# Attention of a fused chain: q, k and v laid out by the host in pairs of heads, highs and lows made in one operation each, the loads of the gates' sums split by pair

## The edit

The host gives q and k with a pair's two heads of 64 dimensions on 128 partitions and 576 positions along each of them (8 x 128 x 576), and v in the layout of its tile, with the pads as zeros. Each is one load of a pair. The turning of q and k on TensorE is gone, with its waits, and so are the pads' memsets. ScalarE makes the high of q in one operation of 128 x 576 out of SBUF in step 1, that of k in step 2; VectorE makes the lows in steps 2 and 3. The broadcast load of the running sums, one of 1152 KB for an iteration before, is one for each pair, with a semaphore of its own. At the start, the loads of q and k of the second pair and of the first weights wait for the first pair's sums.

```diff
-            def load(it, pl, nats, srcs, signal):
...
             def load_qk(it, pl, wait=True):
+                pair = it * 2 + pl
                 if wait:
-                    sp.wait_ge(m["qk_turned"], (it * 2 + pl - 1) * NT)
-                load(it, pl, (q_nat[pl], k_nat[pl]), (q16, k16), qk_loaded[pl])
+                    sp.wait_ge(m["qk_lo"], (pair - 1) * 2)
+                sp.dma_start(q_raw[pl][:, :], q[pair, :, :]).then_inc(qk_loaded[pl], 16)
+                sp.dma_start(k_raw[pl][:, :], k[pair, :, :]).then_inc(qk_loaded[pl], 16)
...
+                sp.dma_start(v_nat[pl][:, :, :].rearrange("p i d -> p (i d)"), v[it * 2 + pl, :, :]).then_inc(v_loaded[pl], 16)
...
+            load_v(0, 0, wait=False)
+            sp.wait_ge(cum_loaded[0], 16)
             load_qk(0, 1, wait=False)
-            load_v(0, 0, wait=False)
             load_piece(sp, w1, w2, 0, 0)
...
# scalar engine
-            act.dma_start(cum_bc[:, 0:4 * S], cum_flat[0:4 * S].partition_broadcast(P)).then_inc(m["cum_loaded"], 16)
+            for pl in range(2):
+                load_cum_pair(act, 0, pl)
+            def q_high(pair, pl):
+                own = (pair - pl) * 16
+                act.wait_ge(qk_loaded[pl], own + 32)
...
+                sc.activation(qT[pl][0][:, :], q_raw[pl][:, :], ACT.Copy, scale=SCALE).then_inc(m["qk_hi"], 1)
+            def k_high(pl):
+                sc.activation(kT[pl][0][:, :], k_raw[pl][:, :], ACT.Copy).then_inc(m["qk_hi"], 1)
...
-                for piece, i, bk, bank_mate in next_pieces(it, n):
-                    act.wait_ge(m["qk_turned"], bank_mate + 1)
-                    qk_high(piece, bk, 1 - n // NT, i)
+                following = next_pair(it, n)
+                if following is not None and n % NT == 1:
+                    q_high(*following)
+                if following is not None and n % NT == 2:
+                    k_high(following[1])
...
# vector engine
-                for piece, i, bk, bank_mate in next_pieces(it, n):
-                    qk_low(bank_mate, bk, 1 - n // NT, i)
+                following = next_pair(it, n)
+                if following is not None and n % NT == 2:
+                    q_low(*following)
+                if following is not None and n % NT == 3:
+                    k_low(*following)
...
# tensor engine
-                pe.wait_ge(m["qk_lo"], (own_piece + (NT if i == 4 and not last_piece else 0)) * 2)
+                pe.wait_ge(m["qk_lo"], it * 4 + (pl * 2 + 2))
...
-                turn_next(it, n)
```

More of the change, by code:

```diff
@@ L66, in moe_chain_kernel @@
     cum_dram = nc.dram_tensor("cum_dram", (BH, S), F32, kind="Internal").ap()
-    q16 = q.rearrange("b h s d -> (b h) s d")
-    k16 = k.rearrange("b h s d -> (b h) s d")
-    v16 = v.rearrange("b h s d -> (b h) s d")
     with ExitStack() as ctx:
@@ L108, in moe_chain_kernel @@
             cum_col = sb("cum_col", [P, NT, BH], F32, a)
-            q_nat = [sb(f"q_nat{i}", [P, NT, P], F32, a) for i in range(2)]
-            k_nat = [sb(f"k_nat{i}", [P, NT, P], F32, a) for i in range(2)]
+            q_raw = [sb(f"q_raw{i}", [P, S], F32, a) for i in range(2)]
+            k_raw = [sb(f"k_raw{i}", [P, S], F32, a) for i in range(2)]
             v_nat = [sb(f"v_nat{i}", [P, NT, P], F32, a) for i in range(2)]
@@ L174, in moe_chain_kernel @@
         half = [wide[0][:, 0:512], wide[0][:, 512:1024], wide[1][:, 0:512], wide[1][:, 512:1024]]
-        names = """consts s_loaded s_relu cum_ready cum_stored cum_loaded cumT_done cum_col_ready qk_turned
+        names = """consts s_loaded s_relu cum_ready cum_stored cumT_done cum_col_ready
             qk_hi qk_lo bias_ready scores_ready max_ready exp_done turned_act turned_dve pT_act pT_dve
@@ L188, in moe_chain_kernel @@
         m = {n: sem(n) for n in names}
+        cum_loaded = [sem(f"cum_loaded{i}") for i in range(2)]
         qk_loaded = [sem(f"qk_loaded{i}") for i in range(2)]
@@ L212, in w2_of @@
             return buf[:, W2 + ft * DM:W2 + (ft + 1) * DM]
-        FIRST_BANKS = [b_[:, 0:2 * P] for b_ in (bank[2], bank[3], half[1], half[3], bank[2])]
         cum_flat = cum_dram.rearrange("h s -> (h s)")
@@ L311, in unit, with next_pair @@
             return u // NT, u % NT
[L313 to L323, removed]
+        def next_pair(it, n):
+            if n >= PAIR_UNITS or (isinstance(it, int) and it == ITERATIONS - 1 and n // NT == 1):
+                return None
+            return it * 2 + (n // NT + 1), 1 - n // NT
         def iterations(step, lag, eng):
@@ L340, in age @@
             return u if u < PAIR_UNITS else None
-        PADS = 4 + 2 + 2 * (1 + NT)
+        PADS = 2 * (1 + NT)
         def score_parts(K):
@@ L356, in key_view, with load_cum_pair @@
             return t[0:R, 0:K].rearrange("p (a k) -> p a k", a=2) if K > 512 else t[0:R, 0:K]
+        def load_cum_pair(eng, it, pl):
+            at = it * (4 * S) + pl * (2 * S)
+            eng.dma_start(cum_bc[:, it % 2 * (4 * S) + pl * (2 * S):][:, 0:2 * S],
+                          cum_flat[at:at + 2 * S].partition_broadcast(P)).then_inc(cum_loaded[pl], 16)
         @block.sync
@@ L379, in load_v @@
                     sp.wait_ge(m["values_ready"], (it * 2 + pl - 1) * NT)
[L380 to L385, removed]
+                sp.dma_start(v_nat[pl][:, :, :].rearrange("p i d -> p (i d)"), v[it * 2 + pl, :, :]).then_inc(v_loaded[pl], 16)
             load_qk(0, 0, wait=False)
             def load_cum(it):
-                sp.dma_start(cum_bc[:, bass.ds(it % 2 * (4 * S), 4 * S)],
-                             cum_flat[bass.ds(it * (4 * S), 4 * S)].partition_broadcast(P)).then_inc(m["cum_loaded"], 16)
+                for pl in range(2):
+                    load_cum_pair(sp, it, pl)
+            load_v(0, 0, wait=False)
+            sp.wait_ge(cum_loaded[0], 16)
             load_qk(0, 1, wait=False)
-            load_v(0, 0, wait=False)
             load_piece(sp, w1, w2, 0, 0)
@@ L405, in load_iteration @@
                 sp.wait_ge(m["cum_stored"], 16)
-                sp.wait_ge(m["cum_loaded"], it * 16)
+                for pl in range(2):
+                    sp.wait_ge(cum_loaded[pl], it * 16)
                 sp.wait_ge(m["bias_ready"], (it - 1) * UNITS + 1)
@@ L564, in _ @@
                     it = half_ * 2 + odd
-                    pool.wait_ge(m["cum_loaded"], it * 16 + 16)
                     for u in range(UNITS):
@@ L568, in _ @@
                         R, K = ROWS[i], KEYS[i]
+                        if u % PAIR_UNITS == 0:
+                            pool.wait_ge(cum_loaded[pl], it * 16 + 16)
                         pool.wait_ge(m["exp_done"], it * UNITS + (u + 1))
@@ L673, in _ @@
             act.wait_ge(m["cum_stored"], 16)
-            act.dma_start(cum_bc[:, 0:4 * S], cum_flat[0:4 * S].partition_broadcast(P)).then_inc(m["cum_loaded"], 16)
+            for pl in range(2):
+                load_cum_pair(act, 0, pl)
+            def q_high(pair, pl):
+                own = (pair - pl) * 16
+                act.wait_ge(qk_loaded[pl], own + 32)
+                if not isinstance(pair, int):
+                    alone(act)
+                sc.activation(qT[pl][0][:, :], q_raw[pl][:, :], ACT.Copy, scale=SCALE).then_inc(m["qk_hi"], 1)
+            def k_high(pl):
+                sc.activation(kT[pl][0][:, :], k_raw[pl][:, :], ACT.Copy).then_inc(m["qk_hi"], 1)
+            q_high(0, 0)
+            k_high(0)
             act.wait_ge(m["cumT_done"], 1)
@@ L679, in _ @@
                           ACT.Copy).then_inc(m["cum_col_ready"], 1)
[L681 to L689, removed]
             def gather_out(it, u):
@@ L889, in _ @@
             ve.memset(valid[:, :, :], 1.0).then_inc(m["sums_cleared"], 1)
-            for nat in (*q_nat, *k_nat):
-                ve.memset(nat[64:P, 0, :], 0.0).then_inc(m["pads_zeroed"], 1)
             dve.wait_ge(m["s_loaded"], 16)
@@ L896, in _ @@
             ve.tensor_tensor_scan(cum[:, :], s_pos, s_pos, 0.0, ALU.add, ALU.max).then_inc(m["cum_ready"], 1)
-            for nat in v_nat:
-                ve.memset(nat[64:P, NT - 1, :], 0.0).then_inc(m["pads_zeroed"], 1)
             for i in range(2):
@@ L906, in _, with q_low, k_low @@
             dve.wait_ge(m["pads_zeroed"], PADS)
[L908 to L918, removed]
+            def q_low(pair, pl):
+                dve.wait_ge(m["qk_hi"], pair * 2 + 1)
+                ve.scalar_tensor_tensor(out=qT[pl][1][:, :], in0=q_raw[pl][:, :], scalar=SCALE, in1=qT[pl][0][:, :].bitcast(F32),
+                                        op0=ALU.mult, op1=ALU.subtract).then_inc(m["qk_lo"], 1)
+            def k_low(pair, pl):
+                dve.wait_ge(m["qk_hi"], pair * 2 + 2)
+                ve.tensor_tensor(kT[pl][1][:, :], k_raw[pl][:, :], kT[pl][0][:, :].bitcast(F32),
+                                 ALU.subtract).then_inc(m["qk_lo"], 1)
+            q_low(0, 0)
+            k_low(0, 0)
             x_flat = x_nat[:, :, :].rearrange("p r c -> p (r c)")
@@ L1279, in _ @@
```

(20 more changed lines are left out.)

## The program it belongs to

```python
B, H, S, D = 2, 8, 576, 64          # q, k, v: (B, H, S, D); s: (B, H, S)
scores = scale * np.matmul(q, k.transpose(0, 1, 3, 2))        # scale = 1/8
cum = np.cumsum(np.maximum(s, 0.0), axis=-1)
bias = -(cum[:, :, :, None] - cum[:, :, None, :])
scores = np.where(causal, -1e9, scores + np.minimum(bias, 0.0))
attn = np.exp(scores - max(scores)); attn = attn / (sum(attn) + 1e-9)
x = matmul(attn, v)                                           # (B, H, S, D) to (1152, 512)
# then an MoE layer with 8 experts, the best one for each row (w_gate, w1, w2),
# then an MoE layer with 4 experts, all of them, weighted by domain_probs (w1, w2)
```

## Where the time went without the edit

| | |
|---|---|
| median of 3 runs | 714.2 us (713.1 to 715.53) |
| the profiled execution | 715.01 us, its span 713.3 us |
| mean granted TensorE clock | 0.982 |
| PE, PEld busy | 674.8 us (95%), 608.6 us (85%) |
| DVE, ACT, POOL busy | 473.5 us (66%), 308.2 us (43%), 286.3 us (40%) |
| HBM read, written | 65.38 MB, 7.55 MB |

### One profiled run, no edit

The page is one execution under the profiler, slowest core; times in us unless marked ns, Lnnn a source line. Parts: engine busy times, 40 slices in busy tenths (PEclk is TensorE's granted clock), DMA queues, the critical chain, the costliest instruction groups (busy, mean ns, idle before and its releaser), DMA issues.

```text
span 713.3 us, 13087 instructions
## 1 busy us (share of the span) xinstructions
PE 674.8 (95%) x4656; PEld 608.6 (85%) x4657; DVE 473.5 (66%) x1169; ACT 308.2 (43%) x772; POOL 286.3 (40%) x279
## 2 busy tenths in 40 slices
PE   6899999978999999989699999999999999999996
PEld 5677777768999999989588899889988998899885
DVE  4677877656888888865755665566557654765474
ACT  2777777505777777623312332233223322332220
POOL 4557665443222221221805423542355235523514
PEclk9999999989999999999899999999999999999999
DMA  7826344337777778620101101210111011100003
GB/s 196 228 51 195 97 127 131 145 110 223 242 237 250 236 234 251 208 88 15 41 6 60 35 26 60 59 36 26 59 60 47 18 56 60 58 13 19 1 1 132
DMA packets 54859, 73.73 MB, mean 103 GB/s; under 512 B 33936, under 2 KB 33936, under 8 KB 54288
## 3 DMA queue, kind: packets, MB, share of 16 engines
q1 hardware_dynamic: 53040, 66.58, 31.2%
q0 software_dynamic: 1584, 5.15, 2.0%
q10 hardware_dynamic: 176, 1.22, 0.5%
HBM read 65.38 MB, written 7.55 MB: 102 GB/s over the span
## 4 chain that ended last, share of the span: by engine, by line
PE 85%; DVE 3%; POOL 3%; issue 3%; DMA 2%; SPq 2%; ACT 1%; DVEq 0%; POOLq 0%; ACTq 0%
PE wide L1561 27%; PE bank L1531 16%; PE wide L1453 6%; PE wide L1531 6%; PE bank L1439 6%; PE bank L1375 4%; PE bank L1357 4%; PE wide L1309 4%; PE wide L1455 3%; PE bank L1441 3%; PE bank L1340 2%; DMA stages<-in_moe_w 1%; PE bank L1516 1%; POOL x_slots L587 1%; PE wide L1314 1%
## 5 line engine op out<-in xcount | busy, mean ns | idle before, releaser
L1249 DVE SCALAR_TENSOR_TENSOR acc<-wide,p,acc 128x512 f32<-128x512 f32 x135 | 101.4, 751 | 72.7 <-PE wide L1561 72.7
L571 POOL TENSOR_TENSOR bias<-cum_bc,cum_col 64x64 f32<-64x64 f32 (+4 forms) x80 | 56.9, 719 | 42.9 <-ACT probs L711 35.3
L1561 PE MATMUL wide<-wr0h,hT0h 128*128 128x512 f32 x144 | 57.6, 400 | 6.1 <-DVE acc L1247 6.1
L643 POOL TENSOR_TENSOR wr1l<-stages,wr1h 128x1024 fp32r<-128x1024 f32 x8 | 19.2, 2397 | 107.5 <-ACT wr1h L786 107.5
L643 POOL TENSOR_TENSOR wr0l<-stages,wr0h 128x1024 fp32r<-128x1024 f32 x7 | 16.8, 2398 | 102.4 <-ACT wr0h L786 102.4
L1561 PE MATMUL wide<-wr0h,hT0l 128*128 128x512 f32 x144 | 57.2, 397 | 0.0
L1561 PE MATMUL wide<-wr0l,hT0h 128*128 128x512 f32 x144 | 57.0, 396 | 0.0
L1561 PE MATMUL wide<-wr1h,hT1l 128*128 128x512 f32 x144 | 56.1, 390 | 0.0
L1561 PE MATMUL wide<-wr1h,hT1h 128*128 128x512 f32 x144 | 56.1, 390 | 0.0
L1561 PE MATMUL wide<-wr1l,hT1h 128*128 128x512 f32 x144 | 56.0, 389 | 0.0
L946 DVE CUSTOM_DVE_ANT_0 bias<-wide,bias 64x64 f32<-64x64 f32 (+4 forms) x80 | 38.6, 484 | 19.7 <-POOL bias L571 11.4
(11 more groups left out here) (311 smaller groups left out, 2192.2 us busy)
## 6 DMA issues: line engine op xcount, KB each, us to landing
stages<-in_moe_w SPq DMA_DIRECT2D x96, 512.0 KB, 4.4
cum_bc<-cum_dram SPq DMA_DIRECT2D x3, 1152.0 KB, 8.2
x_rows<-x_slots SPq DMA_DIRECT2D x7, 384.0 KB, 4.2
q_nat<-in_q SPq DMA_DIRECT2D x16, 128.0 KB, 2.7
k_nat<-in_k SPq DMA_DIRECT2D x16, 128.0 KB, 4.0
v_nat<-in_v SPq DMA_DIRECT2D x16, 128.0 KB, 2.6
cum_bc<-cum_dram ACTq DMA_DIRECT2D x1, 1152.0 KB, 7.0
x_dram<-x_nat SPq DMA_DIRECT2D x1, 1024.0 KB, 6.2
```

What stands on the lines that cost most here:

```text
L571: g.tensor_tensor(bias[u % BIASES][0:R, 0:K], cum_bc[0:R, bass.ds((4 * odd + 2 * pl + hh) * S, K)], cum_col[0:R, i, bass.ds(it * 4 + (2 * ...
L643: g.tensor_tensor(wr[r % 2][1][:, W2AT:ROUND_W], stage[slot], wr[r % 2][0][:, W2AT:ROUND_W].bitcast(F32), ALU.subtract).then_inc(m["w2_lo" ...
L1249: ins = ve.scalar_tensor_tensor(out=acc[:, t, :], in0=y, scalar=p_, in1=acc[:, t, :], op0=ALU.mult, op1=ALU.add)
L1561: last = te.matmul(half[2 + n % 2], hT[r % 2][st][:, b_, t * P:(t + 1) * P], wr[r % 2][mv][:, W2AT + b_ * DM:W2AT + (b_ + 1) * DM], start= ...
```

## A guess before measuring

TensorE was taken to bound the attention; 7.3 us for turnings, 1 us for bubbles and 1 us at the start made 9.3 us off 714.2, giving 705 us, with a range of 699 to 711 us.

## Measured

Change in run time: -0.57%.

The changed kernel took 710.11 us (median of 7 runs, 707.46 to 712.25) against 714.2 us; the ratio is 0.9943, 95% interval 0.9921 to 0.9965. It is 4.1 us faster, where 9.2 us were forecast. The profiled execution took 707.46 us, with a span of 705.6 us, so it is the shortest of the seven.

What follows compares the result with a forecast made beforehand.

Steps and rivals of the forecast that it cites:

- The six turnings of tile 1's step: TensorE's stream in the attention: without them the next matmul starts 0.60 us earlier in each pair.
- The four turnings of tile 2's step: TensorE's stream in the attention: without them the next matmul starts 0.44 us earlier in each pair.
- the 7.3 us in the sum: Attention steps: ten turnings leaving TensorE's stream save 1.04 us for a pair, over seven pairs.
- 1 us for bubbles in the whole attention: Waits of turnings for earlier pieces' lows and of scores for all small pieces: 1 us saved over the attention.
- Four long operations on ScalarE and VectorE in place of twenty short ones: Attention: about as much busy time on ScalarE, a little less on VectorE, both off the path; no time counted.
- the rival by which one of them delays an exponent in each pair: Attention: a long ScalarE copy costs 0.7 us in steps; with slow clock, near 717 us; slower by over 0.3%: chance 0.04.

## Looking back

### Why the direction was right and the size was wrong

The main cause: the change moved both operands of VectorE's lows (the small remainders of q and k) into SBUF, where they collide with GpSimd's operations, and that took back more than half of what the steps could have gained. In six of the eight pairs of heads, the attention took 92.8 us before and 89.3 after, and 84.2 with another operation in the lows' places, a sum over the same 576 columns that lasts as long but has one SBUF operand (the lows themselves left out). So 8.6 us were to be had there, the change gave 3.5, and the collision cost the other 5.2. The whole kernel took 714.2 us before, 710.11 after, and 703.75 with the sum, 705.8 with no lows at all; the last two have the same steps, so the collision's price in the whole time is 4.3 to 6.4 us.

That 703.75 us lies near the 705 that had been forecast is luck. The forecast's sum was 3.1 us too high in one term and some 3 us too low in another, as the following shows.

**The six turnings of tile 1's step, 0.60 us for each pair: right in that step.** The forecast added the 0.60 us between two starts in TensorE's stream. The step fell from 3.28 to 2.68 us in all six middle pairs (that is the 3.6 us of their gain). With the six put back it was 3.28 us again, but the kernel took 711.09 us and so lost only 1.0 us, since the shift also moved the collisions; so the 0.60 us is the step's price, and not the kernel's.

**The four turnings of tile 2's step, 0.44 us for each pair: wrong.** The forecast added up TensorE's stream because TensorE was busy for 97% of a stretch of 20 us (it is 93% from 30 to 140 us). In this step it was VectorE's second maximum that let the next scores start, in the trace before already (the maximum's 0.47 us from 84.36, scores at 84.94), and the turnings lay in that wait. With four turnings put back into the changed kernel the step stayed at 2.31 to 2.45 us and the kernel at 710.51 us. Of the 7.3 us in the sum, 3.1 were not there. What step 2 did gain, 0.8 us in six pairs, came with the maximum: the two pairs where the step had taken 2.9 us fell to 2.31, three of 2.25 to 2.28 rose to 2.42 or 2.44. With the TENSOR_SCALAR that holds that maximum taken out of both kernels, the step took 2.24 to 2.25 us with the turnings and 2.10 without, so there they cost 0.15 us. A high share of busy time hid this, since the turnings themselves filled the wait.

**1 us for bubbles in the whole attention (the turnings' and the scores' waits for the small pieces' lows): too small, and the larger wait was another.** Before, four short lows, waiting for ScalarE's highs, stood ahead of the first maximum of tile 3, which began 1.75 to 1.83 us after the step's scores. After it began at 1.24 to 1.26 in five of six pairs. With the sum in the lows' places this step took 2.83 us, against 3.40 to 3.73 before, which is 4.3 us in six pairs. The changed kernel kept 0.8 of them.

**Four long operations on ScalarE and VectorE in place of twenty short ones, both off the path: wrong for VectorE, the largest error.** ScalarE's long copies cost nothing visible: they are all there in the kernel of 703.75 us, so the rival by which one of them delays an exponent in each pair isn't seen either. VectorE's did. Before, the lows read PSUM and SBUF, and GpSimd's 128x256 subtraction took 730 ns; after, it took 945 ns on average, 1.51 us beside a low of q and 1.24 beside a low of k, and the low of k took 1.11 us in place of 0.74. GpSimd's next operation then fell beside a two-column TENSOR_SCALAR, which adds 1e-9 to the sums of the exponents and stands between VectorE's two maxima of tile 3. The TENSOR_SCALAR lasted 1.16 us (0.50 in the same place before, 0.16 when nothing is in its way), and TensorE stood for 0.85 us before the next scores (0.62 before). Step 4 became 0.23 to 0.46 us longer, and step 3 stayed at 3.60 us in four of six pairs where 2.83 was possible. Three runs show the links: without the TENSOR_SCALAR 705.5 us, with step 3 at 2.55 to 2.88 us but step 4 up to 3.88; without the lows 705.8 us; with one-operand work in their place 703.75 us. The hold of the TENSOR_SCALAR was older than the change: taken out of the kernel before, it gave 4.5 us in six pairs, against 4.2 in the changed one. Its medians say 1.3 us (713.58 to 712.31) and 4.6; what differs between them lies outside these pairs and stays open.

But that pair was shorter all the same, and two traces of variants of the changed kernel (without the TENSOR_SCALAR, and with six turnings put back) have no such stretch there, so the traces don't tie it to the change.

### What to carry to other kernels

When TensorE looks full, take the engine's own waits step by step: ask for each step which event lets the next group start, and count only what leaves the stream in steps that have no such wait. Here one group of turnings was on the path and the other was free, or cost 0.15 us once the wait above it was gone. Look also at what stands ahead of that event on the other engine: it was worth more than the turnings.

Moving an elementwise operation's source from PSUM to SBUF isn't neutral while GpSimd works on SBUF. A two-operand VectorE operation out of SBUF, or a tiny one between two critical operations, is to be priced with GpSimd's longest operation beside it, and which of them meet can change with a shift of 0.6 us.

### What was not expected of the hardware

An addition on 128x2 elements took 0.15 us to 1.16 us. In the traces before and after, each of the 34 that took over 0.2 us ended within 0.03 us of the end of a GpSimd operation, while the reciprocal on the same two columns took 144 to 166 ns in all 80 cases, 56 of them wholly beside a GpSimd operation. And the collision could fall on either side: GpSimd's subtraction at 1.51 us with the low at 0.74, or the low at 1.38 us, in two kernels that differ by six turnings of TensorE.
